# The second MLP in seven products of 2x2 blocks instead of eight

### Which function is being tuned?

```python
def _moe_ref(x, w_in, w_out):       # first MLP
    h = x @ w_in
    g = h * np.cos(h)
    return (g @ w_out).astype(np.float32)

def _moe2_ref(x, w_in, w_out):      # second MLP
    h = np.maximum(x @ w_in, 0.0)
    return (h * h @ w_out).astype(np.float32)
```

### Which lines change?

The second MLP takes two tiles (a "duo", 1024 tokens) and 256 hidden rows (a "fold") at a time, as products of 2x2 blocks in Winograd's form of seven products. A product is six matmuls of 512 columns, as an eighth of the same work was before. A fold takes 42 matmuls up; the down layer takes the seven products one after the other, each over the eight folds of the duo, six matmuls for each.

The weights' sums are made and split during the first MLP (112 pieces by VectorE and ScalarE), stored to DRAM, and come back as 256 KB for each product through a ring of 11 slots, 336 times in all. The second MLP's x is summed by GpSimd and split by ScalarE and VectorE. Each fold of the up layer is combined from PSUM by VectorE (five sums beside ScalarE's copy of the first product), squared, and its four sums of g made by VectorE behind the squares, in `rest_of_fold`, one fold late. The fourth product is added in the bank of the first, the sixth in that of the second, the fifth and the seventh in that of the third, so TensorE waits each time for what was read from the bank (`product_waits`). The output comes out transposed; VectorE's 32x32 transpose and stores in pieces of 32 elements put it right. The diff, cut:

```diff
+    ROLE = (0, 2, 1, 0, 1, 2, 1)
...
+    A_MADE = ((0, A11, None, None), (3, A12, None, None), (6, A22, None, None), (4, A11, A21, ALU.subtract),
+              (1, A21, A22, ALU.add), (2, S1, A11, ALU.subtract), (5, A12, S2, ALU.subtract))
+    B_MADE = ((0, 0, None), (1, 0, (1, 0)), (2, 0, (3, 0)), (3, 2, None), (6, 0, (2, 0)), (5, 3, None), (4, 1, (3, 1)))
...
+    def up_product(t, i, k):
+        return DUO * t + 7 * i + k
...
+    def down_product(t, k, i):
+        return DUO * t + 7 * FOLDS + FOLDS * k + i
...
+    def up_bank(t, i, k):
+        return (5 + 4 * t + 3 * i + ROLE[k]) % 8
...
+    def down_bank(t, s, k):
+        return (5 + 4 * t + 2 * ROLE[k] + s) % 8
...
+    MADE_IN, count = {}, 0
+    for n, p in enumerate(p for p in range(9, 47) if p % 8 in range(1, 7)):
+        MADE_IN[p] = range(count, count + 4 - n % 2)
+        count += 4 - n % 2
...
+            def store_w2(u):
+                n, m = divmod(u, 7)
+                sp.wait_ge(w2_split, u + 1)
+                sp.dma_start(w2_dram[n // FOLDS, n % FOLDS, A_MADE[m][0]], a_made(u)).then_inc(w2_stored[u % 4], 16)
+            def load_ring(m):
+                t, n = divmod(m, DUO)
+                down, n = divmod(n, 7 * FOLDS)
+                i, k = (n % FOLDS, n // FOLDS) if down else divmod(n, 7)
+                if t == 0:
+                    u = 7 * (FOLDS * down + i) + A_POS[k]
+                    sp.wait_ge(w2_stored[u % 4], 16 * (u // 4 + 1))
+                if m < SLOTS:
+                    sp.wait_ge(hidden_ready, STEPS - FC + 4 + m + 1)
+                else:
+                    sp.wait_ge(product_done, m - SLOTS + 1)
+                sp.dma_start(ring(m).bitcast(F32), w2_dram[down, i, k]).then_inc(ring_loaded[m % SLOTS], 16)
...
+            def store_out(o):
+                t, n = divmod(o, 8)
+                block, half = divmod(n, 2)
+                d, side = ((0, 0), (1, 1), (0, 1), (1, 0))[block]
+                row, col = NT * (2 * t + side), P * (2 * d + half)
+                sp.wait_ge(y_turned, o + 1)
+                for a in range(4):
+                    at = slice(32 * a, 32 * a + 32)
+                    sp.dma_start(out[row:row + NT, col:col + P][:, at].rearrange("(j x) b -> x j b", x=32),
+                                 y_out(o, 1)[at].rearrange("x (j b) -> x j b", b=32)).then_inc(out_stored[o % 2], 16)
...
+            def product_waits(q, k):
+                if k == 3:
+                    pe.wait_ge(p1_copied, q + 1)
+                elif k == 4:
+                    pe.wait_ge(p16_summed, q + 1)
+                elif k == 5:
+                    pe.wait_ge(p15_summed, q + 1)
+                elif k == 6:
+                    pe.wait_ge(c22_ready, q + 1)
+            def up_fold(t, i):
+                q = 10 * t + i
+                if i == 0:
+                    pe.wait_ge(x2_lo_ready, 14 * (t + 1))
+                    if t > 0:
+                        pe.wait_ge(c12_ready, q)
+                if i == 1 and t == 0:
+                    for s in out_copied:
+                        pe.wait_ge(s, 2 * TILES)
+                elif i == 1:
+                    pe.wait_ge(c11_ready, q - 1)
+                if i == 2 and t == 0:
+                    pe.wait_ge(h_copied, STEPS)
+                if i >= 2:
+                    for s in (c11_ready, c12_ready, c21_ready):
+                        pe.wait_ge(s, q - 1)
+                for k in range(7):
+                    m = up_product(t, i, k)
+                    pe.wait_ge(ring_loaded[m % SLOTS], 16 * (m // SLOTS + 1))
+                    product_waits(q, k)
+                    to = psum[:, up_bank(t, i, k)]
+                    for c in range(2):
+                        hi, lo = (ring(m)[:, part, P * c:P * c + P] for part in range(2))
+                        pe.matmul(to, hi, x2(t, k, c, 0), start=(k < 3 and c == 0), stop=False, skip_group_check=(k >= 3))
+                        pe.matmul(to, hi, x2(t, k, c, 1), start=False, stop=False, skip_group_check=(k >= 3))
+                        last = pe.matmul(to, lo, x2(t, k, c, 0), start=False, stop=(c == 1), skip_group_check=(k >= 3))
+                    last.then_inc(product_done, 1)
...
+            def down_fold(t, k, i):
+                q, m, r = 10 * t + FOLDS, down_product(t, k, i), 7 * FOLDS * t + FOLDS * k + i
+                if i == 0 and k != 1 and k < 3:
+                    for s in (c11_ready, c12_ready, c21_ready):
+                        pe.wait_ge(s, q - 2 if k == 0 else q - 1)
+                if i == 0 and k == 1:
+                    pe.wait_ge(c11_ready, q)
+                    pe.wait_ge(c12_ready, q - 1)
+                pe.wait_ge(ring_loaded[m % SLOTS], 16 * (m // SLOTS + 1))
+                pe.wait_ge(step_ready, r + 1)
+                for s in range(2):
+                    if i == 0:
+                        product_waits(q + s, k)
+                    to = psum[:, down_bank(t, s, k)]
+                    hi, lo = (ring(m)[:, part, P * s:P * s + P] for part in range(2))
+                    one, end, on = k < 3 and i == 0, i == FOLDS - 1, k >= 3
+                    pe.matmul(to, hi, g_step(r, 0), start=one, stop=False, skip_group_check=on)
+                    pe.matmul(to, hi, g_step(r, 1), start=False, stop=False, skip_group_check=on)
+                    last = pe.matmul(to, lo, g_step(r, 0), start=False, stop=end, skip_group_check=on)
+                last.then_inc(product_done, 1)
...
             def pair(p, window):
                 F, G = 2 * p, p + AHEAD
-                if F + 3 < STEPS_ALL:
+                if F + 3 < STEPS:
                     up(F + 3, window)
+                if p == L1_PAIRS - 1:
+                    up_fold(0, 0)
...
+            def round_a(u, tiles):
+                n, m = divmod(u, 7)
+                one, op = A_MADE[m][1], A_MADE[m][3]
+                hi, lo = a_made(u)[:, 0].bitcast(F32R), a_made(u)[:, 1]
+                if op:
+                    act.wait_ge(w2_summed, 4 * n + m - 2)
+                else:
+                    act.wait_ge(w2_loaded, 32 * (n + 1))
+                    if tiles > 0:
+                        act.wait_ge(y_stored[u % 4], 16 * tiles)
+                    if u >= 4:
+                        act.wait_ge(w2_stored[u % 4], 16 * (u // 4))
+                act.copy(hi, lo if op else a_blocks[:, one]).then_inc(w2_hi_ready, 1)
+            def keep_p1(q, m, bank):
+                act.wait_ge(product_done, m + 1)
+                if q >= 2:
+                    act.wait_ge(c21_ready, q - 1)
+                else:
+                    act.wait_ge(g_lo_ready, STEPS)
+                act.copy(kept(q, 0), psum[:, bank]).then_inc(p1_copied, 1)
+            def fold_up(t, i):
+                q, b11 = 10 * t + i, g_block(t, i, 0)
+                keep_p1(q, up_product(t, i, 0), up_bank(t, i, 0))
+                act.wait_ge(product_done, up_product(t, i, 3) + 1)
+                act.activation(b11, psum[:, up_bank(t, i, 3)], ACT.Relu).then_inc(c11_ready, 1)
+                act.wait_ge(c11_ready, q + 1)
+                act.activation(b11, b11, ACT.Square).then_inc(b11_ready, 1)
+            def fold_down(t, k):
+                for s in range(2):
+                    q, m, o = 10 * t + FOLDS + s, down_product(t, k, FOLDS - 1), 8 * t + s
+                    if k == 0:
+                        keep_p1(q, m, down_bank(t, s, 0))
+                    if k == 3:
+                        act.wait_ge(product_done, m + 1)
+                        if o >= 2:
+                            act.wait_ge(y_turned, o - 1)
+                        act.copy(y_out(o, 0)[:], psum[:, down_bank(t, s, 3)]).then_inc(c11_ready, 1)
+            def round_step(t, k, i):
+                r, nth = 7 * FOLDS * t + FOLDS * k + i, FOLDS * t + i + 1
+                if k in (1, 2, 4, 6):
+                    act.wait_ge(t_made, 4 * (nth - 1) + {4: 1, 1: 2, 2: 3, 6: 4}[k])
+                else:
+                    act.wait_ge({0: b11_ready, 3: b21_ready, 5: b22_ready}[k], nth)
+                if k == 0 and i < 4:
+                    act.wait_ge(c21_ready, (FOLDS + 2) * t + FOLDS - 1 + i // 2)
+                else:
+                    act.wait_ge(product_done, step_product(r - 4) + 1)
+                act.copy(g_step(r, 0), g_block(t, i, k)).then_inc(step_hi, 1)
...
                     copy_out(i - 1)
-                if F + 3 < STEPS_ALL:
+                if F + 3 < STEPS:
                     front(F + 3)
+                for u in MADE_IN.get(p - 1, ()):
+                    round_a(u, p // 8)
+                folds = B_FIRST.get(p, ())
+                if folds:
+                    round_b(0, folds[0])
...
+            def sum_a(u, tiles):
+                n, m = divmod(u, 7)
+                one, two, op = A_MADE[m][1:]
+                if not op:
+                    return
+                dve.wait_ge(w2_loaded, 32 * (n + 1))
...
```

(186 more changed lines are left out.)

330 lines of the change are left out of this document (217 added, 113 removed).

### Where does the old version spend its time?

The page is one execution under the profiler, slowest core; times in us unless marked ns, Lnnn a source line. Parts: engine busy times, 40 slices in busy tenths (PEclk is TensorE's granted clock), DMA queues, the critical chain, the costliest instruction groups (busy, mean ns, idle before and its releaser), DMA issues.

```text
span 1228.0 us, 17916 instructions
## 1 busy us (share of the span) xinstructions
PE 1203.9 (98%) x6096; PEld 980.3 (80%) x6096; DVE 588.2 (48%) x1320; ACT 587.7 (48%) x1212; POOL 611.7 (50%) x689
## 2 busy tenths in 40 slices
PE   6789999999999999999999999999999999999998
PEld 4667888788888888788888888888888888888887
DVE  5567666666666666665556423323223223223222
ACT  4667777677767776777444322222222222222212
POOL 5468866556665566556544334333333333333332
PEclk9899999999999999999999999999999999999999
DMA  5434444334433544342265431131131321311211
GB/s 131 125 91 110 111 106 132 94 96 133 120 94 94 147 107 103 93 127 86 78 187 147 137 124 43 52 114 50 62 105 49 95 68 52 120 44 52 86 44 60
DMA packets 190116, 118.80 MB, mean 97 GB/s; under 512 B 102848, under 2 KB 154176, under 8 KB 190016
## 3 DMA queue, kind: packets, MB, share of 16 engines
q1 hardware_dynamic: 190016, 117.56, 34.1%
HBM read 96.54 MB, written 20.97 MB: 96 GB/s over the span
## 4 chain that ended last, share of the span: by engine, by line
PE 95%; ACT 1%; DVE 1%; DMA 1%; SPq 1%; issue 1%; POOL 0%; ACTq 0%; DVEq 0%; POOLq 0%
PE psum L575 14%; PE psum L577 14%; PE psum L576 14%; PE psum L594 8%; PE psum L599 7%; PE psum L601 7%; PE psum L600 7%; PE psum L596 7%; PE psum L595 7%; PE psum L670 4%; PE psum L634 3%; PE psum L655 3%; DMA raw<-in_q_dram 1%; PE psum L609 0%; ACT probs L789 0%
## 5 line engine op out<-in xcount | busy, mean ns | idle before, releaser
L489 POOL TENSOR_SCALAR w_out_hi<-w_out_raw 128x512 fp32r<-128x512 f32 x192 | 132.8, 692 | 552.2 <-PE psum L601 312.4
L575 PE MATMUL psum<-x_parts,w_in_hi 128*128 128x512 f32 x768 | 299.2, 390 | 2.8 <-ACT hs L822 2.8
L577 PE MATMUL psum<-x_parts,w_in_lo 128*128 128x512 f32 x768 | 299.0, 389 | 0.0
L576 PE MATMUL psum<-x_parts,w_in_hi 128*128 128x512 f32 x768 | 298.8, 389 | 0.0
L491 POOL TENSOR_TENSOR w_out_lo<-w_out_raw,w_out_hi 128x512 fp32r<-128x512 f32 x192 | 262.9, 1369 | 16.0
L1038 DVE TENSOR_TENSOR g_lo<-act_a,g_hi 128x512 fp32r<-128x512 f32 x192 | 145.4, 757 | 215.1 <-ACT g_hi L834 210.1
L824 ACT ACTIVATE hs<-psum 128x512 f32<-128x512 f32 x96 | 57.4, 598 | 363.0 <-PE psum L577 363.0
L575 PEld LDWEIGHTS psum<-x_parts,w_in_hi 128*128 128x128 f32 x768 | 144.2, 188 | 33.4 <-issue 3.8
L577 PEld LDWEIGHTS psum<-x_parts,w_in_lo 128*128 128x128 f32 x768 | 144.2, 188 | 30.1
L576 PEld LDWEIGHTS psum<-x_parts,w_in_hi 128*128 128x128 f32 x768 | 144.2, 188 | 29.7
L594 PE MATMUL psum<-g_hi,w_out_hi 128*128 128x512 f32 x384 | 157.8, 411 | 0.6 <-POOL w_out_lo L491 0.6
(11 more groups left out here) (74 smaller groups left out, 1500.1 us busy)
## 6 DMA issues: line engine op xcount, KB each, us to landing
w_out_raw<-in_moe_w_out_dram SPq DMA_DIRECT2D x192, 256.0 KB, 2.7
vals<-in_v_dram SPq DMA_DIRECT2D x80, 112.0 KB
w_stage<-in_moe_w_in_dram SPq DMA_DIRECT2D x32, 256.0 KB, 3.0
w_dram<-w_stage SPq DMA_DIRECT2D x16, 512.0 KB, 3.3
y_dram<-y_stage SPq DMA_DIRECT2D x24, 256.0 KB, 3.9
x_raw<-y_dram SPq DMA_DIRECT2D x6, 1024.0 KB, 5.5
out_dram<-y_stage SPq DMA_DIRECT2D x24, 256.0 KB, 3.3
raw<-in_k_dram SPq DMA_DIRECT2D x144, 32.0 KB, 2.1
```

What stands on the lines that cost most here:

```text
L575: pe.matmul(to, hi, x[:, 0, c], start=(c == 0), stop=False)
L576: pe.matmul(to, hi, x[:, 1, c], start=False, stop=False)
L577: last = pe.matmul(to, lo, x[:, 0, c], start=False, stop=(c == KC - 1))
```

### What were the times without the change?

| | |
|---|---|
| median of 3 runs | 1227.28 us (1226.15 to 1229.29) |
| profiled execution: its time, its span | 1229.87 us, 1228.0 us |
| granted TensorE clock, mean | 0.995 |
| TensorE matmuls (PE) | 1203.9 us busy, 98%, x6096 |
| VectorE (DVE) / ScalarE (ACT) / GpSimd (POOL) | 588.2 / 587.7 / 611.7 us busy |
| TensorE's share of the chain that ended last | 95% |
| DMA | 118.80 MB, mean 97 GB/s |

### What happened to the run time?

The edit cost 3.6% of the run time.

The changed kernel takes 1272.02 us (median of 4 runs, 1267.92 to 1276.84) beside 1227.36 us: 1.0364 of the time before, 95% interval [1.0335, 1.0393]. It was to take 1211 us. The profiled execution took 1267.92 us, its span is 1266.1 us.

The account below looks back on a forecast made before the run. The second MLP was taken as bound by TensorE. From 1227 us, 65 us saved and 29, 3, 8, 6 and 5 us added gave 1213 us, or 1211 us with operations closer together; range 1180 to 1234 us.

Parts of the forecast that it names:

- The gain: Second MLP: 2304 matmuls cut to 2016, 288 fewer at 0.226 us, 65 us off the path that sets the end.
- its sum of 1213 us: Whole kernel: 1227 us less saved matmuls plus added costs, before operations lying closer together made it 1211 us.
- 29 + 3 us: Second MLP's up layers: TensorE stalls about 1.4 us in 21 folds, 29 us, and some 3 us in the first folds.
- the extra for the first duo: First folds of the up layers, which carry weight sums too: some 3 us more of TensorE stall.
- 8 us by estimate: Second MLP's down layer: ring loads, bursts of four sums and transposes, and the change of layers cost 8 us.
- predicted 5 us: First MLP: added ScalarE rounding ahead of the exponentials delays VectorE and frees the hidden bank later, 5 us.
- predicted 6 us more: End of the kernel: last sums, transposes and stores in small pieces take 6 us more than the present 3.2 us.
- The strongest counter-case: First MLP: TensorE stalls over 1 us in some 23 pairs, ring dry behind small stores, 1240 us; chance of slower 0.14.
- The ring's rate: Second MLP's weight loads: the ring was put at 188 GB/s.
- VectorE's 8.3 us of work in folds of 9.5 us: Up layer fold: VectorE's 12 operations of about 0.69 us fit within TensorE's 42 matmuls, but their order does not.

Follow-up runs that it names:

- the kernel at 1199.06 us: Changed kernel with x loads earlier and roundings later, rest of fold spread, first duo's second half and weights' pieces later, output stores earlier: 1199.06 us, 0.9767.
- the two large repairs alone: Changed kernel with only the next duo's x loaded earlier and rounded later, and VectorE's rest of a fold spread: 1217.56 us, 0.9916.

### Why was the prediction wrong?

The prediction said 1211 us; it was 1272 us, and the sign was wrong too: slower, not faster. The gain came as forecast, 288 matmuls fewer, 65.3 us at the measured pace of 0.2267 us. What was mis-sized is the sum of what the new order makes TensorE wait for. A duo is two tiles (1024 tokens), and its up layer goes by eight folds of 256 hidden rows, each of seven products; its down layer takes the seven products one after the other. By the trace of the changed kernel, in the fastest of its four executions (1267.92 us), the terms of its sum of 1213 us were 15.7 us too small (up layers), 30.8 (down layers and change of layers) and 15.9 (first MLP), and 1.6 too large (tail); a gain of 8.4 us in the head was not in it:

- **Up layers: predicted 29 + 3 us, measured 47.7.** The mechanism was right: the seventh product of a fold waits for VectorE's read of the fifth, which stands behind six operations of the fold before. The wait in each steady fold is 1.42 us, as predicted, which is about 30 us in 21 folds. Putting those six operations elsewhere in the fold, and nothing else, took 36.9 us off (1235.16 us). Too small was the extra for the first duo: 22.1 us were lost there, where the other two lost 12.7 and 12.9. In its second to fifth fold TensorE waited 1.75, 2.76, 2.87 and 2.42 us; in each of these VectorE sums or splits the last pieces of the weights between the six operations and the read of the fifth product. The clock was at 1.2 GHz for 12.4 us of this layer.
- **Down layers and change of layers: predicted 8 us by estimate, measured 31.0 in the down layers, and 7.8 between the layers before the first product.** This is the step that failed most. The prediction named ring loads and bursts of sums, and not the preparation of the next duo's x, which is in the diff. ScalarE works up to four steps ahead of TensorE, so a rounding placed four steps behind its load comes to it while the load is being issued; it waited 5.7 and 7.0 us for it in the first duo, and since an engine takes its instructions in turn, the roundings of g that TensorE needed stood behind. Issuing these loads three steps earlier and placing the roundings one to two steps later took 21.2 us off (1250.8 us). The third duo, which prepares none, lost only 2.6 us. The Trainium skill's page "PSUM — Partial Sum Buffer", section "Engine vs sequencer instructions", states that ScalarE's, VectorE's and GpSimd's queues are strictly first in, first out; the trace agrees: while ScalarE stood 5.70 us at a rounding whose data was not there, the next roundings of g, the first of which was due 1.36 us behind the one before, came only when that one was done.
- **First MLP: predicted 5 us, measured 4.7 in pairs 0 to 44 and 16.2 from pair 44 to the last hidden step.** The forecast spread its work over all pairs and took the sum of the work for the measure; at the end of the first MLP the preparation of the first duo's x falls on pairs that have no attention any more and so are shorter (10.9 us instead of 13 to 14). No single cause was found to carry it, and how it divides stays open. Tried one by one: the weights' pieces put behind the products h*cos(h) gave 1.5 us and a later rounding of x 3.7 us, both within the scatter; leaving out GpSimd's subtractions, beside which VectorE's operations are slower, gave 8.5 us. Pairs are counted here by their hidden steps, pair 44 from step 88 on.
- **Tail: predicted 6 us more, measured 4.4 more. Head: not predicted, 8.4 us less.** The diff issues the loads of q and k and the moves of key tails one group earlier; with that alone put back the kernel took 5.8 us more (1277.78 us, by intervals that overlap), and the first hidden step started at 58.8 us, where kernels with the new order have 52.1 to 55.4. Without this gain the change would have come out slower still.
- **The clock.** The prediction counted all waits at their own length. In the profile the granted clock is 1.2 GHz for 37.5 us between 685 us and the end of the last matmul (the windows show 0.91 and 0.95 at 700 to 900 us), which is at most 19 us of work lost (TensorE waited for part of that time), contained in the terms above. Each of these stretches begins in or behind a wait of 2.4 us or more, though not every such wait has one (3.54 us at 656 us and 2.76 us at 758 us have none); in the second and third duo, with 1.42 us in each fold, the up layers stay at 2.4 GHz throughout. In the kernel at 1199.06 us, with all orders mended, 13.7 us at 1.2 GHz are left.
- **The strongest counter-case named 1240 us** by stalls in the first MLP's attention pairs and a ring that runs dry. Neither was it: those pairs lost only 4.7 us in all, and no wait for the ring stands among TensorE's waits; the repaired kernel moves 211 GB/s in the second MLP where the changed one moved 184. (The ring's rate was given as 188 GB/s; 262144 bytes for each 1.36 us are 193.)

The main cause of the measured outcome is thus the order in which ScalarE, VectorE and the loads get their work, not its amount: with the same operations and bytes in another order the kernel takes 1199.06 us, 0.9767 [0.9754, 0.9781] of the kernel before, 73 us less than as written. The two orders that carry most of it (the rest of a fold, the loads of x) give 54.5 of these 73 us. Of the rest about 9 us lie in the second and third duo, where the earlier issue of the output's stores is the only further change; the rest was not taken apart.

### What carries over to other kernels?

When matmuls are saved on a kernel that TensorE bounds, write down, for each engine that feeds it, the queue in order with the time at which each operand is there, and not only the sum of the work: VectorE's 8.3 us of work in folds of 9.5 us fitted, and still cost 1.42 us in every fold. An engine that runs n steps ahead reaches a step n steps before TensorE does; a load that it needs has to be issued that much earlier again plus its latency. And look at the places where two preparations overlap (the end of a stage, the change of layers) by themselves: here the pairs at the end of the first MLP were shorter than those before (10.9 us) and lost more.

### What did the runs show that was not expected?

- A VectorE operation with two inputs takes 0.69 us alone and 1.5 to 1.7 us beside a GpSimd subtraction of 128x512 (1.67 in the changed kernel at the end of the first MLP, 1.53 in the kernel with the four sums of g on GpSimd). The Trainium skill's page "Perfetto Trace Analysis", section "Optimizing Scalar/DVE Operations", says that the two share a read port and that moving work between them may not help; the run with the four sums on GpSimd agrees in part: it took 8.1 us less than the changed kernel, where another order on VectorE alone gave 36.9.
- Four pieces of the weights in each pair instead of four and three in turn made the first 40 pairs 60 us longer (from 8.4 us ahead of the kernel before to 51.4 behind), since ScalarE came to pieces whose load had just been issued (43 us of waits).
- With the last 256 KB of the output issued from a second queue the end lies 7.5 us behind the last matmul, with one queue 7.9. The last stores can't be issued before the last transpose, so the second queue shortened the issue of the eight stores only from 4.1 to 3.5 us.
- With the two large repairs alone VectorE's transposes still waited 11.8 us for the output's stores, and 1.6 us once these were issued two steps earlier (with the edits at the end of the first MLP in the same run); the second and third duo then lost 4.8 us instead of 14.1.
